# Turning y by 32 x 32 blocks on VectorE, with x and y brought to their partitions through DRAM tensors

**Profile.** How to read it: one execution, slowest core, us unless ns; L and a number is a source line. 1 busy time by engine, 2 the same in 40 slices (tenths; PEclk the granted TensorE clock), 3 DMA queues, 4 the chain that set the end, 5 groups by cost and what they waited for, 6 DMA issues and landing times.

```text
span 1383.9 us, 19360 instructions
## 1 busy us (share of the span) xinstructions
PE 1346.6 (97%) x7146; PEld 1217.8 (88%) x7146; DVE 1242.6 (90%) x1511; ACT 1071.4 (77%) x1454; POOL 369.0 (27%) x204
## 2 busy tenths in 40 slices
PE   6999999999999999999999999999999999999977
PEld 5889889889889899899899899899889998998966
DVE  7778899999989999899999999998898998888998
ACT  3487787787788787787887788788787878778976
POOL 0343142232324224052332314233142331200000
PEclk9999999999999999999999999999999999999989
DMA  9200110102002010100202002010100201000000
GB/s 239 78 33 16 21 49 7 56 12 60 16 14 62 4 56 16 50 26 9 62 6 59 16 15 61 5 55 16 58 16 10 62 1 50 16 13 16 13 8 18
DMA packets 57615, 48.33 MB, mean 35 GB/s; under 512 B 11056, under 2 KB 53554, under 8 KB 57520
## 3 DMA queue, kind: packets, MB, share of 16 engines
q1 hardware_dynamic: 57456, 47.09, 12.8%
q0 software_dynamic: 64, 0.00, 0.0%
HBM read 25.55 MB, written 6.29 MB: 23 GB/s over the span
## 4 chain that ended last, share of the span: by engine, by line
PE 87%; DVE 6%; ACT 2%; SPq 2%; issue 2%; DMA 1%; DVEq 0%
PE ring L393 48%; PE acc L421 38%; SPq L326 1%; DVE work L833 1%; DVE work L826 1%; DVE work L849 1%; DVE work L819 1%; DVE work L813 1%; DVE work L840 1%; PE ring L447 1%; DVE u L807 1%; PE ring L467 1%; ACT work L576 0%; PE ring L450 0%; DMA window<-in_x_dram 0%
## 5 line engine op out<-in xcount | busy, mean ns | idle before, releaser
L421 PE MATMUL acc<-out_w,work 128*128 128x192 f32 x2048 | 366.6, 327 | 5.0 <-DVE work L849 4.7
L421 PEld LDWEIGHTS acc<-out_w,work 128*128 128x128 f32 x2048 | 340.6, 191 | 10.4 <-DVE work L849 5.2
L393 PE MATMUL ring<-yt,in_w 128*128 128x512 f32 (+1 forms) x1360 | 336.5, 386 | 8.2 <-DMA yt<-ys 7.0
L566 ACT ACTIVATE work<-ring,coef 128x512 f32<-128x512 f32 (+1 forms) x272 | 181.8, 669 | 161.2 <-PE ring L393 158.8
L393 PEld LDWEIGHTS ring<-yt,in_w 128*128 128x128 f32 x1360 | 246.1, 190 | 53.6 <-issue 7.5
L421 PE MATMUL acc<-out_w,u 128*128 128x192 f32 x1536 | 282.7, 326 | 3.6 <-DVE u L807 3.5
L701 POOL TENSOR_TENSOR mixed<-mixed,prod 128x768 f32<-128x768 f32 (+1 forms) x90 | 190.7, 2119 | 280.5 <-DVE work L833 274.1
L421 PEld LDWEIGHTS acc<-out_w,u 128*128 128x128 f32 x1536 | 255.7, 190 | 10.5 <-DVE u L807 4.2
L393 PE MATMUL ring<-xt,gate_w 128*128 128x512 f32 (+1 forms) x1020 | 262.8, 388 | 1.5 <-DVE val_w L768 0.8
L393 PE MATMUL ring<-xt,val_w 128*128 128x512 f32 (+1 forms) x1020 | 252.1, 377 | 1.8 <-DVE work L819 1.8
L393 PEld LDWEIGHTS ring<-xt,val_w 128*128 128x128 f32 x1020 | 184.8, 188 | 37.9 <-DVE work L819 2.6
(11 more groups left out here) (60 smaller groups left out, 876.8 us busy)
## 6 DMA issues: line engine op xcount, KB each, us to landing
window<-in_x_dram SPq DMA_DIRECT2D x14, 960.0 KB, 5.4
yt<-ys SPq DMA_DIRECT2D x120, 64.0 KB, 2.0
xt<-blocks SPq DMA_DIRECT2D x416, 16.0 KB, 1.8
out_dram<-zsb SPq DMA_DIRECT2D x52, 96.0 KB, 4.5
out_w<-in_moe_w_out_dram SPq DMA_DIRECT2D x1, 1536.0 KB, 18.9
mixw<-in_weight_gen_dram SPq DMA_DIRECT2D x13, 112.0 KB, 4.4
out_w<-in_moe_w_out_dram SPq DMA_DIRECT2D x2, 576.0 KB, 8.1
work<-in_moe_w_in_dram SPq DMA_DIRECT2D x2, 512.0 KB
```

Source lines behind the costliest of these rows:

```text
L393: last = nc.tensor.matmul(dst, wt[:, c], xs[:, 0:n], start=at == 0, stop=at == 4)
L421: last = nc.tensor.matmul(dst, src[:, n * P:(n + 1) * P], w[:, i, :], start=i == 0 and n % 2 == 0, stop=i == last_i and n % 2 == 1, skip_g ...
L566: nc.scalar.activation(den(n), h, ACT.Abs, scale=coef[:, 6:7])
```

**Old kernel.**

- time, median of 3 runs: 1385.02 us (1384.97 to 1386.24)
- the profiled execution's own time: 1385.64 us
- its span in the profile: 1383.9 us
- TensorE products (PE) busy: 1346.6 us, 97%
- VectorE (DVE) busy: 1242.6 us, 90%
- ScalarE (ACT) busy: 1071.4 us, 77%
- GpSimd (POOL) busy: 369.0 us, 27%
- mean granted clock of TensorE: 0.995 of full
- chain of waits, TensorE's share: 87% of the span
- x's turn on VectorE (L778), 128x768 from SBUF, mean: 979 ns
- ScalarE's two copies of y from PSUM (L594, L595), mean: 603 and 411 ns
- windows 592 to 612 and 612 to 633: VectorE busy: 18.91 of 20 us and 19.14 of 21 us

**Task.**

```python
# attn: softmax over 7 taps, 8 heads of 24 columns
out = np.einsum('bshk,bskhg->bshg', w, x_unf)          # x of the next stage
# moe: 192 -> 1536 -> 192
gate = 1.0 / (1.0 + np.exp(-(x @ w_gate)))
y = (gate * (x @ w_val)) @ w_out
# moe2: 192 -> 2048 -> 192
h = y @ w_in
P = a[0] + a[1] * h + a[2] * h2 + a[3] * h3            # h2 = h*h, h3 = h2*h
Q = 1.0 + np.abs(b[0]) * np.abs(h) + np.abs(b[1]) * h2
out = (P / (Q + 1e-06)) @ w_out
```

**Patch.** For tiles 3 to 15, y is no longer copied to SBUF and transposed by TensorE. VectorE turns it in blocks of 32 x 32 out of the PSUM accumulator `acc1`, in two instructions, into a buffer `y_stage`. Four transfers write the blocks to a tensor in DRAM in their right places, SyncE waits until they have landed, and three transfers read it back: 128 rows into one buffer, 64 rows twice into the other. ScalarE and VectorE then make the high and low parts from SBUF. x of these tiles goes through a DRAM tensor in the same way, with 4 writes and 3 reads in place of 40 transfers, and since its tokens are then in their own order, one store per tile is left where there were four. Tiles 0, 1, 2 and 16 keep the old path.

```diff
-            elif u == "Y" and k % 4 == 0 and 1 <= k // 4 <= NCH:
+            elif u == "Y" and k % 4 == 0 and 1 <= k // 4 <= NCH and k // 4 - 1 not in TURNED:
...
+        y_stage = sb("y_stage", [P, J * D])
+        ysb, y_side = y_stage[:, 0:J * DA], y_stage[:, J * DA:J * D]
+        x_turned = nc.dram_tensor("x_turned", (D, T), F32).ap()
+        y_turned = nc.dram_tensor("y_turned", (D, T), F32).ap()
...
             def move_x(j):
...
                 sp.wait_ge(s_turn, turned(j))
+                wait(sp, s_upper, 16 * turned(j - 1))
+                wait(sp, s_lower, 32 * turned(j - 1))
+                by_blocks = x_turned.rearrange("(b c) t -> c b t", c=32)
+                for q in range(4):
+                    src = blocks32[32 * q:32 * (q + 1), :].rearrange("c (b t) -> c b t", t=P)
+                    sp.dma_start(by_blocks[:, :, q * P:(q + 1) * P], src).then_inc(s_x_written, 16)
+                sp.wait_ge(s_x_written, 64 * turned(j))
                 wait(sp, s_val, F1 * (j - 1))
-                for b in range(4):
-                    for q in range(4):
-                        move(b, q, xt[j % 2][1], 32 * b, s_upper)
-                for b in range(2):
-                    for q in range(4):
-                        for h in range(2):
-                            move(4 + b, q, xt[j % 2][3], 32 * b + DB * h, s_lower)
+                sp.dma_start(xt[j % 2][1][:, :].bitcast(F32), x_turned[0:DA, :]).then_inc(s_upper, 16)
+                for h in range(2):
+                    sp.dma_start(xt[j % 2][3][h * DB:(h + 1) * DB, :].bitcast(F32), x_turned[DA:D, :]).then_inc(s_lower, 16)
+
+            def move_y(j):
+
+                if j not in TURNED:
+                    spread_y(j)
+                    return
+                sp.wait_ge(s_y_turn, 2 * turned(j))
+                wait(sp, s_y_upper, 16 * turned(j - 1))
+                wait(sp, s_y_lower, 32 * turned(j - 1))
+                by_blocks = y_turned.rearrange("(b c) t -> c b t", c=32)
+                for n in range(4):
+                    src = y_stage[32 * n:32 * (n + 1), :].rearrange("c (b t) -> c b t", t=P)
+                    sp.dma_start(by_blocks[:, :, n * P:(n + 1) * P], src).then_inc(s_y_written, 16)
+                sp.wait_ge(s_y_written, 64 * turned(j))
+                wait(sp, s_h, F2 * (j - 1))
+                sp.dma_start(yt[j % 2][1][:, :].bitcast(F32), y_turned[0:DA, :]).then_inc(s_y_upper, 16)
+                for h in range(2):
+                    sp.dma_start(yt[j % 2][3][h * DB:(h + 1) * DB, :].bitcast(F32), y_turned[DA:D, :]).then_inc(s_y_lower, 16)
...
             def out1(m):
                 j, i = divmod(m, F1)
                 if i == 0:
-                    wait(pe, s_ysb, j)
+                    if j - 1 in TURNED:
+                        pe.wait_ge(s_y_turn, 2 * turned(j - 1))
+                    else:
+                        wait(pe, s_ysb, j)
...
             def y_high(j):
...
+                if j in TURNED:
+                    act.wait_ge(s_y_upper, 16 * turned(j))
+                    nc.scalar.copy(dst[0][:, :], dst[1][:, :].bitcast(F32)).then_inc(s_yh, 1)
+                    act.wait_ge(s_y_lower, 32 * turned(j))
+                    nc.scalar.copy(dst[2][:, :], dst[3][:, :].bitcast(F32)).then_inc(s_yh, 1)
+                    return
...
+            def y_turn(j):
+                if j not in TURNED:
+                    return
+                dve.wait_ge(s_out1, F1 * (j + 1))
+
+                if j - 1 in TURNED:
+                    dve.wait_ge(s_y_written, 64 * turned(j - 1))
+                else:
+                    dve.wait_ge(s_yT, j - turned(j - 1))
+                for h in range(2):
+                    nc.vector.transpose(y_stage.rearrange("p (b n r) -> p b n r", n=J, r=32)[:, :, 2 * h:2 * h + 2, :],
+                                        acc1[:, h, 0:2 * D].rearrange("p (n b c) -> p b n c", n=2, c=32)
+                                        ).then_inc(s_y_turn, 1)
...
             def y_low(j):
...
+                if j in TURNED:
+                    nc.vector.tensor_tensor(dst[1][:, :], dst[1][:, :].bitcast(F32), dst[0][:, :].bitcast(F32),
+                                            ALU.subtract).then_inc(s_y, 1)
+                    dve.wait_ge(s_yh, 2 * j + 2)
+                    nc.vector.tensor_tensor(dst[3][:, :], dst[3][:, :].bitcast(F32), dst[2][:, :].bitcast(F32),
+                                            ALU.subtract).then_inc(s_y, 1)
+                    return
...
                 quotient(p - 2)
+                if k % 4 == 3:
+                    y_turn((k + 1) // 4 - 1)
```

More of the change, by code:

```diff
@@ L133, in moe_kernel @@
         x_side = sb("x_side", [P, J * 2 * DB])
-        ysb = sb("ysb", [P, J * DA])
-        y_side = sb("y_side", [P, J * DB])
+        y_stage = sb("y_stage", [P, J * D])
+        ysb, y_side = y_stage[:, 0:J * DA], y_stage[:, J * DA:J * D]
         zsb = sb("zsb", [P, J, D])
         ident = sb("ident", [P, P])
+        x_turned = nc.dram_tensor("x_turned", (D, T), F32).ap()
+        y_turned = nc.dram_tensor("y_turned", (D, T), F32).ap()
         u1 = [sb(f"u1_{n}", [P, T]) for n in range(NU)]
@@ L214, in moe_kernel @@
         s_turn = sem("x_blocks_turned")
-        s_upper = sem("x_upper_rows_moved")
-        s_lower = sem("x_lower_rows_moved")
+        s_x_written = sem("x_turned_written")
+        s_y_turn = sem("y_blocks_turned")
+        s_y_written = sem("y_turned_written")
+        s_y_upper = sem("y_upper_rows_loaded")
+        s_y_lower = sem("y_lower_rows_loaded")
+        s_upper = sem("x_upper_rows_loaded")
+        s_lower = sem("x_lower_rows_loaded")
         s_gate = sem("gate_done")
@@ L250, in wait @@
                 eng.wait_ge(s, value)
-        def stored(j):
-            return sum(16 * J if c in TURNED else 16 for c in range(j + 1))
         def wait_bank(pe, u, i, half=0):
@@ L322, in move_x @@
             def move_x(j):
-                def move(b, q, dst, at, signal):
-                    src = blocks32[32 * q:32 * (q + 1), b * P:(b + 1) * P]
-                    sp.dma_start(dst[at:at + 32, q * P:(q + 1) * P].bitcast(F32), src).then_inc(signal, 16)
                 sp.wait_ge(s_turn, turned(j))
-                wait(sp, s_val, F1 * (j - 1))
-                for b in range(4):
-                    for q in range(4):
-                        move(b, q, xt[j % 2][1], 32 * b, s_upper)
@@ L345, in store @@
                 sp.wait_ge(s_zsb, j + 1)
[L346 to L351, removed]
+                sp.dma_start(out_rows[:, OFFS[j]:OFFS[j + 1], :], zsb[:, 0:BLOCKS[j], :]).then_inc(s_store, 16)
             sp.dma_start(weights(0), wg_rows[:, 0:OFFS[1] * HK]).then_inc(s_weights[0], 16)
@@ L371, in _ @@
                 if c >= 3:
-                    spread_y(c - 3)
+                    move_y(c - 3)
                 if c - 1 in TURNED:
@@ L377, in _ @@
                     store(c - 4)
-            spread_y(NCH - 3)
+            move_y(NCH - 3)
             store(NCH - 4)
-            spread_y(NCH - 2)
+            move_y(NCH - 2)
             store(NCH - 3)
-            spread_y(NCH - 1)
+            move_y(NCH - 1)
             for j in range(NCH - 2, NCH):
                 store(j)
-            sp.wait_ge(s_store, stored(NCH - 1))
+            sp.wait_ge(s_store, 16 * NCH)
         @block.tensor
@@ L411, in in2 @@
                     pe.wait_ge(s_y, 2 * j + 2)
-                    pe.wait_ge(s_ys, 128 * (j + 1))
+                    if j not in TURNED:
+                        pe.wait_ge(s_ys, 128 * (j + 1 - turned(j)))
                 if j == 0:
@@ L458, in y_transposes @@
             def y_transposes(j):
-                pe.wait_ge(s_ysb, j + 1)
+                pe.wait_ge(s_ysb, j + 1 - turned(j))
                 transposes("Y", j, lambda n: ysb[:, n * P:(n + 1) * P], lambda n: y_side[:, n * P:(n + 1) * P],
@@ L498, in _ @@
                                 keep_busy(8, F1)
-                    elif k % 4 == 0 and 1 <= k // 4 <= NCH:
+                    elif k % 4 == 0 and 1 <= k // 4 <= NCH and k // 4 - 1 not in TURNED:
                         y_transposes(k // 4 - 1)
@@ L533, in x_high @@
                 if j in TURNED:
-                    act.wait_ge(s_upper, 256 * turned(j))
+                    act.wait_ge(s_upper, 16 * turned(j))
                     nc.scalar.copy(dst[0][:, :], dst[1][:, :].bitcast(F32)).then_inc(s_xh, 1)
-                    act.wait_ge(s_lower, 256 * turned(j))
+                    act.wait_ge(s_lower, 32 * turned(j))
                     nc.scalar.copy(dst[2][:, :], dst[3][:, :].bitcast(F32)).then_inc(s_xh, 1)
@@ L546, in y_high @@
                 dst, n = yt[j % 2], tokens(j)
-                act.wait_ge(s_yT, j + 1)
                 wait(act, s_h, F2 * (j - 1))
+                if j in TURNED:
[4 more added lines that the diff above has]
+                    return
+                act.wait_ge(s_yT, j + 1 - turned(j))
```

(14 more changed lines are left out.)

**Predicted.** The prediction took TensorE's own work to bound the steady part: 8.6 us saved by removing y's transposes, less perhaps 1 to 2 us lost, gave 1378 us as likeliest, with a range of 1374 to 1393.

**Effect.** Change in run time: -0.89%.

| | before | after |
|---|---|---|
| time, median (5 runs each) | 1386.24 us (1384.97 to 1388.47) | 1373.11 us (1372.05 to 1374.23) |
| span of the profiled execution | 1383.9 us | 1371.3 us |
| TensorE busy | 1346.6 us | 1336.1 us |
| VectorE busy | 1242.6 us | 1237.2 us |
| transfers (packets, MB) | 57615, 48.33 | 46587, 58.49 |

The ratio after to before is 0.9911, with a 95% interval of 0.9901 to 0.9922: faster by 12 to 13 us, where 1378 had been forecast and 1374 was the lower end of the range.

The account below looks back on a forecast made before the run.

Parts of the forecast that it names:

- TensorE's own time sets the pace, and six transposes a tile leave it: Steady part, 600 to 690 us: TensorE's work sets the pace; losing y's transposes saves 8.6 us over 13 tiles.
- x's move brings nothing but an earlier window: x's move: cut from 40 issues to 7, so the next window is asked for some microseconds earlier; no gain priced.
- The earlier window moves GpSimd out of VectorE's long operations: 600 to 690 us: GpSimd's work moves out of the stretch with VectorE's longest operations; no separate size given.
- The round trip takes 11 to 12 us and 1 to 2 us of the gain are lost: y's way through DRAM: turned by 597.2, written near 603, read near 608.5; perhaps 1 to 2 us lost in all.
- The strongest way to the other side: y's trip takes 11 to 12 us or more; TensorE waits 1 to 2 us a tile; about 1395 us.
- VectorE, busy 18.9 of 20 us, can take the turn: Steady part: VectorE gains y's turn, x's having taken 0.98 us, and about 0.3 us in the lower split.

**Why the prediction was right in its direction and too small in its size.**

The measured ratio is 0.9911 (0.9901 to 0.9922), 12 to 13 us; I had forecast 7 us, 1378, and a range down to 1374, and the time was 1373.11. Two terms of the sum failed: what x's shorter move brings, which was put at nothing, and the loss by y's trip through DRAM, put at 1 to 2 us, of which nothing was seen.

- **TensorE's own time sets the pace, and six transposes a tile leave it: 8.6 us.** Right, and the main cause. With six transposes put back into TensorE's order, and all else of the change kept, the kernel took 1382.18 us, 9.0 us more. The traces give 0.69 us a tile, 0.66 us for the transposes and 0.03 us around them. Neither the copies that ScalarE lost nor the waits at y carried it.
- **x's move brings nothing but an earlier window.** This step failed, by omission. x of tile 3 arrived late: the 32 issues of 0.59 us in a row that its old move needed (the forecast counted 40 a tile; the kernel has 32) stood between its turn and its last landing, VectorE stood still for it, and TensorE lost 2.25 us. With x of that tile alone through DRAM the kernel was 2.5 us faster than before. The profile of the kernel before had it in its chain by line, "SPq L326 1%" of the span, and I had looked for the limit between 600 and 690 us only, where the issues end no wait. A share on the chain, however small, that belongs to the code being changed is a place to look at before it is left out of the sum.
- **The earlier window moves GpSimd out of VectorE's long operations.** (The window is the load of the next tile's input, which SyncE issues behind x's move.) Right as a mechanism, and not put into the sum. With the window held back in the changed kernel the trace lost 2.4 us between tiles 2 and 15, with VectorE busy 842 us in place of 808 for the same work. What it brought against the kernel before is not shown apart: 1.1 us were gained at four tiles beyond the transposes, but 1.0 of them, at tiles 10 and 13, appeared both with x's path changed alone (window early, transposes kept) and with y's path changed alone (window late, transposes gone).
- **The round trip takes 11 to 12 us and 1 to 2 us of the gain are lost.** This term was mis-sized: 7.8 us, and no wait of VectorE or TensorE for it was seen in the steady part. I had priced each landing at 4.6 us from the stores to the output, since they too are 96 KB out of 32 partitions. Writes to the new tensor landed in 1.9 us and reads in 3.0 us. What made those stores slow was neither their size nor their pattern in DRAM, but the window's load of 960 KB issued just ahead of them: in the kernel before, the stores of the last tiles, with no such load ahead, landed in 1.9 us, and with the window held back in the changed kernel the store of 384 KB, which then stood 0.4 us behind the load, took 5.9 us in place of 2.5. The price of 1.9 us stood in the trace of the kernel before, outside the stretch I had read. y was back at 598.8, and VectorE came to it at 599.6.
- **The strongest way to the other side: a trip of 11 to 12 us makes TensorE wait.** It did not happen, but its size was about right. With y written twice the trip was 10.8 us, TensorE lost 0.65 us a tile, and the kernel took 1384.76 us, level with the kernel before (ratio 0.9991, 0.9982 to 1.0001). With y written three times the trip was 14.4 us, TensorE lost 4.4 us a tile, and the kernel took 1437.58 us. Between the two, 11.5 us would cost some 1.4 us a tile, an estimate. The change works with a margin of under 3 us, and not by a wide one.
- **VectorE, busy 18.9 of 20 us, can take the turn.** Right. With the turn done twice the tiles from 2 to 15 kept their length to 0.01 us, and the kernel took 1375.04 us, 1.9 us more, which the trace has outside these tiles.

So the sum had one term of the three (9.0 us of transposes, 2.25 us at tile 3, 1.1 us at four tiles, together 12.3 of the 12.6 us between the spans), and then took off a loss that rested on a landing time taken from stores queued behind a large load. Both errors went the same way.

**What to carry to other kernels.**

Where one engine has no gap in the steady part, its own instructions are worth their whole time, and the question for what replaces them is only whether the result is back before the first engine behind it in line stands still: price the trip piece by piece, by transfers that go out under the same conditions, with nothing large just ahead of them, and not only of the same size, and probe the margin by doing the trip twice. Many small transfers from one queue cost their issues, here 0.59 us each; two passes through DRAM with 7 issues beat 32 direct moves by 179 us on y's path and mattered in a single tile on x's. And look at every stretch where the changed code stands on the chain of waits, the filling of the pipeline too, before the sum is made from the steady part.

**What was not expected of the hardware.**

A store of 384 KB to the output landed in 2.5 us (median) when the 960 KB load of the next tile's input had been issued 10 us earlier, and in 5.9 us when it had been issued 0.4 us earlier, in two kernels that differ in nothing but the moment of that load.

A wait of 1.8 us of TensorE was followed in one kernel by a granted clock of 0.66 and 0.77 over 6 us and in another, with a wait of the same length at the same place, by none; it cost the first 1.6 us more. With waits of about 11 us in each tile the mean granted clock fell to 0.942, and 179 us were lost, where the two kinds of wait that grew make up 147 us over the whole trace (136.4 + 15.9, less 5.2 in the kernel after).

The Trainium skill, "TensorE: Matmul & The Clock Gate", section "What's actually happening", says that the monitor which sets the clock runs free of the kernel's start. By that rule the same wait may or may not be punished; these two traces are in keeping with it, and no run here shows more of it.
